# First MLP of an attention + two-MLP kernel: input products of the last 1536 tokens as Strassen blocks

### Which function is being tuned?

```python
# attention: B, H, S, D = 4, 8, 576, 64, causal, with a bias from running sums of s
x = attention(q, k, v, s)            # reshaped to 2304 tokens x 512
# first MLP: w1, w2 are 512 x 1024, w3 1024 x 1024, w_out 1024 x 512
a = x @ w1
b = x @ w2
x = ((a * b) @ w3) @ w_out
# second MLP
h = x @ w_in                         # 512 x 1024
solu = h * softmax(h)
out = (layer_norm(solu) * g_ln) @ w_out2
```

### What was edited?

The first two tiles of 384 tokens stay as they were ("plain"). The last 1536 tokens go in two passes of 768 (two token tiles). In each pass, a chunk takes a 2 x 2 block product: two f tiles (f and f+4) by two halves of the 512 inputs, times two halves of the inputs by two token tiles. It forms the four result blocks from seven block products in place of eight (Winograd's form of Strassen's scheme), eight chunks a pass (four pairs of f tiles, each for `w1` and `w2`). A block product is six matmuls of 384 columns.

- POOL makes four sums of weight blocks for each chunk, splits the seven operands into high and low parts, and SyncE's queue stores them to DRAM (`wx_dram`). They come back during the products through a ring of four buffers, two products in each, once for each pass.
- VectorE makes four sums of activation blocks for each pass; ScalarE and VectorE split the seven operands.
- The products land in eight PSUM banks in turn; ScalarE copies two of each seven, VectorE adds them up to the four blocks. After the odd chunk (`w2`) VectorE multiplies the two results, and both engines split them.
- The weights of the second MLP are split by POOL during the passes, stored in DRAM (`w2_dram`), and loaded after the last input product. Before, only the output weights of the second MLP went through DRAM.

Core of the diff:

```diff
-TILES = TOK // NT
+PLAIN = 2
+WTILES = (TOK - PLAIN * NT) // (2 * NT)
+WCH = FT
+OPS = 7
+STEPS = OPS * WCH
+BANKS = 8
+RING = 4
+A21, A11, S2, S1, S3, A12, S4, A22 = range(8)
+B11, T2, T1, T3, B21, B22, T4 = range(7)
+F_ORDER = [f for f in range(FT) if f % (FT // 2) != FT // 2 - 1] + [FT // 2 - 1, FT - 1]
...
+        with ExitStack() as ph:
+            xs_hi = sb(ph, "xs_hi", [P, OPS, 2, NT], f32r)
+            with ExitStack() as pr:
+                ts = sb(pr, "ts", [P, OPS, 2, NT])
+            xs_lo = sb(ph, "xs_lo", [P, OPS, 2, NT], f32r)
+            ring = sb(ph, "ring", [P, RING, 2, 2, 256], f32r)
+            whi = sb(ph, "whi", [P, 1, CHUNK], f32r)
+            s1 = sb(ph, "s1", [P, NT])
...
+            def load_wx(c):
+                if c == 0:
+                    e.wait_ge(wlo_ready, NWA)
+                else:
+                    e.wait_ge(wxlo_ready, c)
+                f, w = divmod(c, 2)
+                for g, first, step in ((f, A11, A12 - A11), (f + FT // 2, A21, A22 - A21)):
+                    src = w12[g, :, DM * w:DM * w + DM].rearrange("p (k n) -> p k n", k=2)
+                    e.dma_start(blocks[:, first:first + step + 1:step, :], src).then_inc(wx_loaded, 16)
+
+            def store_wx(c):
+                e.wait_ge(wxlo_ready, c + 1)
+                e.dma_start(wx_dram[:, OPS * c:OPS * c + OPS], wx_out[:, :, :, :].bitcast(f32)).then_inc(wx_stored, 16)
+
+            def load_ring(w, q):
+                n = STEPS // 2 * w + q
+                if w == 0:
+                    e.wait_ge(wx_stored, 16 * ((2 * q + 1) // OPS + 1))
+                since(e, prod_done, 2 * (n - RING) + 2)
+                e.dma_start(ring[:, n % RING, :, :, :].bitcast(f32), wx_dram[:, 2 * q:2 * q + 2])\
+                    .then_inc(ring_loaded[n % RING], 16)
...
+            load_wx(0)
+            load_wx(1)
+            store_wx(0)
+            load_wx(2)
+            store_wx(1)
+            e.wait_ge(x_ready, PAIRS)
+            for m in range(NWO):
+                src = w3o_dram[:, :, m * P:(m + 1) * P]
+                e.dma_start(wo_raw[:, m, :].rearrange("p (k n) -> p k n", n=P), src).then_inc(wo_loaded[m], 16)
+            for c in range(2, WCH - 1):
+                load_wx(c + 1)
+                store_wx(c)
+            e.wait_ge(ab_mm, FT * PLAIN)
+            for q in range(RING):
+                load_ring(0, q)
+            store_wx(WCH - 1)
+            for q in range(RING, STEPS // 2):
+                load_ring(0, q)
+                if q == 10:
+                    load_w2(0)
+                if q == 17:
+                    load_w2(1)
+                    store_w2(0)
+            for q in range(RING):
+                load_ring(1, q)
+            for m in range(2, 6):
+                e.wait_ge(x2_mm, KT * PLAIN + 2 * (m - 2) + 1)
+                store_w2(m - 1)
+                load_w2(m)
+            for q in range(RING, STEPS // 2):
+                load_ring(1, q)
+                if q == 8 or q == 15:
...
+            e.wait_ge(w2_stored, 32 * (NWI + NWG))
+            e.wait_ge(prod_done, STEPS * WTILES)
+            e.wait_ge(abwlo_ready, 2 * FT * WTILES)
+            for m in range(NWI + NWG):
                 for part, w in enumerate((wb_hi, wb_lo)):
...
+            def combine(c):
+
+                def block(n):
+                    return blocks[:, n:n + 1, :]
+
+                e.wait_ge(wx_loaded, 32 * (c + 1))
+                e.tensor_tensor(block(S1), block(A21), block(A22), ALU.add).then_inc(wx_step, 1)
+                e.tensor_tensor(block(S3), block(A11), block(A21), ALU.subtract).then_inc(wx_step, 1)
+                e.wait_ge(wx_step, 4 * c + 1)
+                e.tensor_tensor(block(S2), block(S1), block(A11), ALU.subtract).then_inc(wx_step, 1)
+                e.wait_ge(wx_step, 4 * c + 3)
+                e.tensor_tensor(block(S4), block(A12), block(S2), ALU.subtract).then_inc(wx_step, 1)
+                e.wait_ge(wx_step, 4 * c + 4)
+                if c == 0:
+                    e.wait_ge(pv_all, PAIRS - 1)
+                    e.wait_ge(nmax_ready[NU - 1], PAIRS)
+                since(e, wx_stored, 16 * c)
+                x, hi, lo = blocks[:, A11:, :], wx_out[:, :, 0, :], wx_out[:, :, 1, :]
+                e.tensor_scalar(hi, x, 1.0, 1.0, ALU.mult, ALU.mult).then_inc(wxhi_ready, 1)
+                e.wait_ge(wxhi_ready, c + 1)
+                e.tensor_tensor(lo, x, hi.bitcast(f32), ALU.subtract).then_inc(wxlo_ready, 1)
...
-            e.wait_ge(x_ready, PAIRS)
-            for n in range(NWA, NWA + NWO):
-                split_w(n)
+            for c in range(2):
+                combine(c)
+            for m in range(NWO):
+                split_wo(m)
+            for c in range(2, WCH):
...
-            with e.Fori(1, TILES - 1) as n:
-                mlp1(n)
-
...
+            mlp1(1)
+
+            read = (s1_copied, u2_ready, s5_copied, u3_ready, c11_ready, t3_ready, c21_ready)
+
+            def w_product(w, s):
+
+                g, (c, i) = STEPS * w + s, divmod(s, OPS)
+                if c == 0:
+                    e.wait_ge(xslo_ready, OPS * w + i + 1)
+                if g % 2 == 0:
+                    e.wait_ge(ring_loaded[g // 2 % RING], 16 * (g // 2 // RING + 1))
+                if s < BANKS:
+                    if w > 0:
+                        e.wait_ge(x2_ready, KT * PLAIN + 2 * KT * (w - 1) + s + 1)
+                    elif s < 4:
+                        e.wait_ge(ab_ready, FT * PLAIN)
+                    else:
+                        e.wait_ge(x2_ready, KT * (PLAIN - 1) + s - 3)
+                else:
+                    c_old, i_old = divmod(s - BANKS, OPS)
+                    e.wait_ge(read[i_old], WCH * w + c_old + 1)
+                x = ring[:, g // 2 % RING, g % 2, :, :]
+                for k in range(2):
+                    ws = slice(P * k, P * k + P)
+                    for t, (part, y) in enumerate(((0, xs_hi), (0, xs_lo), (1, xs_hi))):
+                        mm = e.matmul(ps[:, bank(c, i), 0:NT], x[:, part, ws], y[:, i, k, :],
+                                      start=(k == 0 and t == 0), stop=(k == 1 and t == 2))
+                mm.then_inc(prod_done, 1)
+
+            def w_out(w, g):
+
+                m, j = divmod(g, 2)
+                if w == WTILES - 1 and g >= 4:
+                    e.wait_ge(x2_ready, KT * PLAIN + 2 * KT * w + g - 3)
+                else:
+                    c_old, i_old = divmod(STEPS - BANKS + w_bank(w, g), OPS)
+                    e.wait_ge(read[i_old], WCH * w + c_old + 1)
+                for n, f in enumerate(F_ORDER):
+                    if g == 0:
+                        e.wait_ge(abwlo_ready, 2 * FT * w + 4 * (f % (FT // 2)) + (1 if f < FT // 2 else 4))
+                    for t, (x, part) in enumerate(((wo_hi, 0), (wo_hi, 1), (wo_lo, 0))):
+                        mm = e.matmul(ps[:, w_bank(w, g), 0:NT], x[:, m, f * P:(f + 1) * P], abw(f, j, part),
+                                      start=(n == 0 and t == 0), stop=(n == FT - 1 and t == 2))
+                mm.then_inc(x2_mm, 1)
+
+            for w in range(WTILES):
+                for s in range(STEPS):
+                    w_product(w, s)
+                if w < WTILES - 1:
+                    for g in range(2 * KT):
+                        w_out(w, g)
 
             def h_rows(n):
                 e.wait_ge(ylo_ready, n + 1)
                 since(e, solu_ready, n)
...
+            def xs_split(w):
+
+                if w == 0:
+                    e.wait_ge(ab_mm, FT * PLAIN)
+                else:
+                    e.wait_ge(prod_done, STEPS * w)
+                direct = {B11: (0, 0), B21: (1, 0), B22: (1, 1)}
+                for i in (B11, T2, T1, T3, B21, B22, T4):
+                    if i in direct:
+                        x = xblock(w, *direct[i])
+                    else:
+                        x = ts[:, i, :, :]
+                        e.wait_ge(xs_step, 4 * w + (4 if i == T4 else 3))
+                    e.activation(xs_hi[:, i, :, :], x, ACT.Copy).then_inc(xshi_ready, 1)
...
+            def w_chunk(w, c):
+
+                n, first = WCH * w + c, STEPS * w + OPS * c
+                e.wait_ge(prod_done, first + 1)
+                since(e, c11_ready, n)
+                e.activation(s1[:, :], ps[:, bank(c, 0), 0:NT], ACT.Copy).then_inc(s1_copied, 1)
+                e.wait_ge(prod_done, first + 3)
+                since(e, t3_ready, n)
+                e.activation(s5[:, :], ps[:, bank(c, 2), 0:NT], ACT.Copy).then_inc(s5_copied, 1)
+                if c % 2 == 0:
+                    return
+                if n == 1:
+                    e.wait_ge(wx_stored, 16 * WCH)
+                for q, (i, j, b) in enumerate(AB):
+                    f = c // 2 + FT // 2 * i
+                    e.wait_ge(abw_ready, 2 * n - 2 + q + 1)
+                    e.activation(abw(f, j, 0), b_blk[:, b, :], ACT.Copy).then_inc(abwhi_ready, 1)
...
+            def w_chunk(w, c):
+
```

(237 more changed lines are left out.)

14 lines of the change are left out of this document (3 added, 11 removed).

### What does the profiler show before the change?

One profiled execution on the slowest core, in us unless ns is written; L12 is line 12 of the kernel. 1 busy time (PEld: TensorE's weight loads), 2 busy tenths in 40 slices (PEclk: granted clock), 3 DMA queues, 4 the chain that ended last, 5 costly groups with the idle time before them and its releaser, 6 DMA issues.

```text
span 733.7 us, 12743 instructions
## 1 busy us (share of the span) xinstructions
PE 728.5 (99%) x4790; PEld 666.1 (91%) x4790; DVE 349.4 (48%) x782; ACT 289.9 (40%) x639; POOL 219.1 (30%) x192
## 2 busy tenths in 40 slices
PE   9999999999999999999999999999999999999998
PEld 8878888888899999999999999999988888888886
DVE  5647777777762403212212123024666566565653
ACT  5348778877872312212212122123322222222321
POOL 4847999999930990000000000000000000000000
PEclk9999999999999999999999999999999999999999
DMA  9799887787530364000000000005000000000001
GB/s 258 220 216 283 195 208 194 194 209 178 128 98 1 115 229 173 0 1 0 0 0 0 0 0 0 0 1 205 24 15 21 22 29 14 29 14 29 14 29 44
DMA packets 27787, 62.21 MB, mean 85 GB/s; under 512 B 5360, under 2 KB 13552, under 8 KB 27248
## 3 DMA queue, kind: packets, MB, share of 16 engines
q1 hardware_dynamic: 27760, 61.86, 30.0%
HBM read 45.38 MB, written 11.75 MB: 78 GB/s over the span
## 4 chain that ended last, share of the span: by engine, by line
PE 99%; ACT 0%; DVE 0%; issue 0%; POOL 0%; POOLq 0%
PE ps L698 27%; PE ps L761 14%; PE ps L816 13%; PE ps L790 13%; PE ps L623 6%; PE ps L655 5%; PE ps L548 5%; PE ps L597 3%; PE ps L598 3%; PE ps L799 2%; PE ps L668 1%; PE ps L606 1%; PE ps L605 1%; PE ps L676 1%; PE ps L532 1%; PE ps L544 0%
## 5 line engine op out<-in xcount | busy, mean ns | idle before, releaser
L522 POOL TENSOR_TENSOR st<-st,mhalf 128x1 f32<-128x1 f32 x18 | 9.9, 551 | 433.1 <-DVE st L1206 433.1
L698 PE MATMUL ps<-x_hi,wa_hi 128*128 128x384 f32 x384 | 128.7, 335 | 0.2 <-issue 0.2
L698 PE MATMUL ps<-x_hi,wa_lo 128*128 128x384 f32 x384 | 128.3, 334 | 0.0
L698 PE MATMUL ps<-x_lo,wa_hi 128*128 128x384 f32 x384 | 128.3, 334 | 0.0
L1128 DVE TENSOR_TENSOR ab<-a_sb,ps 128x384 f32<-128x384 f32 x48 | 26.6, 555 | 187.8 <-ACT a_sb L907 187.8
L874 ACT ACTIVATE prob<-prob,nmax 128x128 f32<-128x128 f32 (+2 forms) x144 | 83.0, 578 | 12.6 <-DVE nmax L1093 12.6
L907 ACT ACTIVATE a_sb<-ps 128x384 f32<-128x384 f32 x48 | 23.6, 492 | 124.9 <-PE ps L698 124.9
L698 PEld LDWEIGHTS ps<-x_hi,wa_hi 128*128 128x128 f32 x384 | 72.1, 188 | 0.5 <-issue 0.4
L698 PEld LDWEIGHTS ps<-x_lo,wa_hi 128*128 128x128 f32 x384 | 72.1, 188 | 0.0
L698 PEld LDWEIGHTS ps<-x_hi,wa_lo 128*128 128x128 f32 x384 | 72.1, 188 | 0.0
L761 PE MATMUL ps<-ab_hi,wo_lo 128*128 128x384 f32 x192 | 64.2, 334 | 0.0
(11 more groups left out here) (132 smaller groups left out, 1465.0 us busy)
## 6 DMA issues: line engine op xcount, KB each, us to landing
qraw<-qT SPq DMA_DIRECT2D x32, 288.0 KB, 4.4
kraw<-kT SPq DMA_DIRECT2D x32, 288.0 KB, 4.5
kb<-kst SPq DMA_DIRECT2D x16, 288.0 KB
out<-osb SPq DMA_DIRECT2D x18, 256.0 KB, 2.0
vv<-v_main SPq DMA_DIRECT2D x16, 256.0 KB, 4.5
raw<-w SPq DMA_DIRECT2D x8, 512.0 KB, 6.9
gw_dram<-gw_split SPq DMA_DIRECT2D x4, 1024.0 KB, 4.8
w_two<-w3T SPq DMA_DIRECT2D x5, 512.0 KB, 4.3
```

Of the source, the lines that this page charges most:

```text
L698: mm = e.matmul(o, x[:, f, ws], y[:, k, :], start=(k == 0 and t == 0), stop=(k == KT - 1 and t == 2))
```

### What were the times without the change?

| what | value |
|---|---|
| median of 3 runs | 736.96 us (736.31 to 738.27) |
| profiled execution | 735.37 us, span 733.7 us |
| TensorE busy | 728.5 us (99% of the span) |
| VectorE busy | 349.4 us (48%) |
| ScalarE busy | 289.9 us (40%) |
| POOL busy | 219.1 us (30%) |
| DMA | 62.21 MB, mean 85 GB/s |
| granted TensorE clock | 1.00 |

### Did it help?

The edit cost 4.1% of the run time.

The kernel with the change took 768.34 us (764.48 to 769.60, 4 runs) against 737.62 us before: 1.041 times as long (95% interval 1.0375 to 1.0451). The forecast was 743 us; the direction was right, the time far outside the range. The profiled execution took 769.60 us, its span is 767.8 us.

What follows compares the result with a forecast made beforehand. The prediction took TensorE to bound the kernel where the change acts. Its terms, -16.5 (saving), +16 (late start), +4.4 (output products' wait) and +2 (late ring loads), summed to +6 us: 743 us, range 730 to 753 us.

Steps and rivals of the forecast that it cites:

- the late start: Start of the changed products: TensorE idles 11 us until the first ring load lands, then 5 us more; 16 us added.
- late ring loads: Ring of weight operands during the products: loads arriving late add 2 us, a flat allowance.
- The saving: TensorE's input products of the four changed tiles, 132 us: seven block products in place of eight take away 16.5 us.
- the output products' wait: After each pass's last chunk VectorE runs on, so the output products wait about 2.2 us, twice; 4.4 us added.
- the chain on POOL: Eight weight combinations from 209.2 us, each 9 us of work and 4.4 us waiting for its load, ending near 335 us.
- combination 7: Seventh of eight weight combinations on POOL: ends near 322 us; only then is the first ring load issued, landing at 329 us.
- the first stop: TensorE before the changed products: ready at 318.2 us, first ring load landing at 329 us, so 11 us idle.
- a second: TensorE after the ring's first eight products, 8.3 us: the next load follows the eighth weight combination, 5 us more idle.
- the period: Time per weight combination on POOL: 9 us of work plus 4.4 us waiting for its load, 13.4 us.

### Why the forecast had the direction and not the size

**Main cause.** The block products do save what they should: with the weight sums made once and the second MLP's weight traffic taken out of the passes, a pass takes 58.24 us and the kernel 723.7 us, 12.7 us under the kernel before. The change loses 31.5 us to weight sums that come too late: with one weight combination (POOL's four sums and split for one chunk) in place of eight the kernel took 736.8 us, against 768.3 us. It loses another 13.1 us to the second MLP's weights on the DMA engines beside a ring of four slots (736.8 against 723.7 us).

**What failed.** The forecast named these two costs and made both too small: 16 us for the late start, where the runs showed 31.5 us, and 2 us for late ring loads, where they showed 13.1 us. It put the slower clock after a stop at nothing; the runs showed 9.6 us of it in the two passes, contained in these figures. The saving less the output products' wait, -12.1 us by the forecast, was right: without the two costs the kernel came out 12.7 us under the kernel before. The direction came out right because the costs named are the ones that outweighed the saving; by the forecast's own sizes it hung on 6 us.

**The saving (right).** Predicted 16.5 us; two passes of 58.24 us in place of 132 us are 15.5 us.

**The late start (mechanism right, term too small).** The forecast had the chain on POOL and the queue that issues the first ring load only behind combination 7, at 11 us for the first stop and 5 us for a second. Measured: 24.1 us, then 2.5 us. Combination 7 ended at 334.2 us, not 322, for three reasons:

- the period was 14.3 us, not 13.4: a combination waits for its load (4.1 us) and also for the store of the one before (1.4 us), which the sum left out (the work itself took 8.8 us, near the forecast's 9, though its rows add up to 8.4: a sum of 256 columns took 0.73 us and not 0.6);
- the output weights of the first MLP, queued behind a load and a 1792 KB store, reached POOL at 249.3 us, and the third combination ended at 274.2 us where the forecast's chain gives 268;
- one combination took 16.9 us, while VectorE worked on operands in SBUF.

The first ring load then took 8.8 us to arrive (forecast 7), behind 2.3 MB issued just before. Changing the queue's order made the products start at 318.8 us, but gave back only 12 us (756.5 us): TensorE stopped again for 17.2 us, because results could not be written before the last weight sum had left the buffer whose SBUF they share. So the order was part of it, and the rest was POOL's chain together with that buffer; the shared buffer was in no term of the forecast, and no run parts it from the chain.

The two stops are 26.6 of the 31.5 us. Between the profiled executions with eight combinations and with one, pass 1 differs by 5.5 us (70.2 and 64.8 us, the second stop among them) and pass 2 by 3.3 us (67.8 and 64.5 us), though all sums are made before pass 2. In pass 2, 1.9 us of that is more waiting for the ring and 1.4 us more busy time at a lower clock (0.95 and 0.97). Why is open; executions of the changed kernel alone scatter by 5 us.

**Late ring loads (the term that failed by the largest factor).** The forecast added 2 us without working them out. A load took 5.2 us in the median and up to 10.2 us, and the ring gave it about three pairs of products, 6.2 us; the second MLP's weights, 12 MB in 512 KB pieces, shared the engines. Measured against passes of 58.24 us, the two passes of the changed kernel lost 21.5 us (12.0 and 9.5): 11.9 us of waiting for the ring, of which 2.5 us is the second stop counted above, and 9.6 us of busy time at a lower clock. The windows of the kernel after show it around one stop, and what follows it:

```profile
core 0: us, PE busy (x) PEld busy (x) DVE busy (x) ACT busy (x) POOL busy (x), PEclk, DMA share, GB/s
...
384.00:388.00 4.00, 3.15 (x18) 2.83 (x17) 3.81 (x8) 1.04 (x3) 0.00 (x0) 1.00 0.91 329
388.00:392.00 4.00, 1.38 (x8) 1.06 (x7) 0.55 (x1) 0.49 (x1) 0.85 (x1) 1.00 1.03 419
392.00:396.00 4.00, 3.68 (x12) 3.68 (x13) 0.55 (x1) 0.00 (x0) 2.56 (x2) 0.57 0.46 182
396.00:400.00 4.00, 4.00 (x25) 4.00 (x24) 2.20 (x5) 0.61 (x2) 0.00 (x0) 1.00 0.60 148
```

The DMA engines are full (419 GB/s), TensorE starves, and when the data is there it runs at a granted clock of 0.57. The forecast priced no clock at all; in the two passes the mean clock was 0.93 and 0.95. The Trainium skill, "TensorE: Matmul & The Clock Gate", section "HAM oscillation", describes the pattern: waits for DMA between stretches of matmuls make the next stretch begin at the low clock; the trace agrees at this stop, with 12 matmuls in 4 us there against 25 at the full clock. Not every such stop was followed by a low clock (below). With eight slots of one product in the same space the kernel took 754.1 us, 14 us less, with the same bytes: the loads' latency against the ring's depth and piece size counts for most of it. That the engines fill up for some microseconds at a time is shown too, so both count.

**The output products' wait (right).** Predicted 2.2 us twice; the two output stages show 1.3 us of waiting each, and the one between the passes takes 34.9 us against 33.2 us for two of the old ones, 1.7 us.

**Sum.** First stop 24.1, passes 21.5, output stages 3.0 (1.7 and 1.3), saving -15.5: 33.1 us; besides, TensorE reached the changed stage 1.9 us later. The spans of the two profiled executions differ by 34.1 us, so some 1 us the other way is not accounted for. The medians differ by 30.7 us.

### What carries over to other kernels?

Before saving products on the bound engine, follow the new operands back to where they are made, and add up that chain with every wait for a buffer (load and store), its place in the queue, and the buffers that share its memory. A ring is deep enough if its lookahead covers the worst landing time under all traffic of that stage, not the median of a quiet one: against a lookahead of 6.2 us, landings of at most 5.9 us (without the second MLP's weight traffic) cost no wait, landings of up to 10.2 us did. Smaller pieces in the same space are cheap depth. A stop of the bound engine can cost more than its length: after some of the stops here, not after all, the clock was slow.

### What did the runs show of the hardware?

**The clock after short stops.** After a stop of 2.45 us (of the kernel after, ending at 471.05 us) the clock was low, as after the stop of 24.1 us:

```profile
324.00:328.00 4.00, 0.00 (x0) 0.00 (x0) 0.00 (x0) 0.00 (x0) 2.81 (x4) 0.51 0.76 323
...
344.00:348.00 4.00, 3.43 (x11) 3.46 (x12) 0.00 (x0) 0.49 (x1) 3.92 (x2) 0.50 0.79 324
...
471.00:475.00 4.00, 3.96 (x14) 3.96 (x15) 1.63 (x2) 0.00 (x0) 3.83 (x3) 0.59 0.57 230
```

0.50 is the lower of the two levels, 1.2 of 2.4 GHz; in the kernel before, without such stops, the mean clock was 1.00. The length of a stop does not decide it alone. With the queue's order changed, stops of 2.78 and 2.86 us in pass 2 were followed by the full clock, and the mean clock of that pass was 1.00 where the kernel after, with stops of 2.45 and 2.52 us, had 0.95. The first 2 us after a stop, with that order and then in the kernel after:

```profile
457.53:459.53 2.00, 2.00 (x11) 2.00 (x12) 0.62 (x2) 0.00 (x0) 1.83 (x3) 1.00 0.66 268
...
471.05:473.05 2.00, 2.00 (x6) 2.00 (x7) 0.00 (x0) 0.00 (x0) 1.83 (x3) 0.50 0.96 387
```

What makes the difference no run shows.

**POOL and VectorE slow each other down.** In the kernel after, POOL's sum of 256 columns took 0.72 us at 324 us and twice that while VectorE split the activations:

```profile
308.36 1.45 POOL L586 TENSOR_TENSOR raw<-raw 128x256 f32<-128x256 f32 x1
```

VectorE's split of 128x768 took 0.95 us at least, 4.8 us at most. With one weight combination and without the second MLP's weight traffic POOL did nothing in that stretch or in the passes, and all 14 of these splits took 950 to 958 ns:

```profile
L1434 DVE TENSOR_TENSOR xs_lo<-ts,xs_hi x8: 950/950/952, 310.2 to 392.0; 128x768 fp32r<-128x768 f32 x8
L1434 DVE TENSOR_TENSOR xs_lo<-xT,xs_hi x6: 950/951/958, 309.3 to 391.2; 128x768 fp32r<-128x768 f32 x6
```

In the kernel before, VectorE's product of one SBUF and one PSUM operand took 553 to 556 ns in all 48 cases, while its subtraction of two SBUF operands ranged from 557 to 2732 ns. The Trainium skill, "GPSIMD Engine Reference", section "1. Specifications", has the two engines share SBUF interfaces, with contention for VectorE instructions of two SBUF inputs; these rows agree. On the critical chain it shows in the one combination of 16.9 us, 2.5 us over its neighbours of 14.4 us.

**DMA rate.** With one core at work the engines moved up to 419 GB/s over 4 us at a share of 1.03. The Trainium skill, "DMA: Bandwidth & Descriptors", section "Specifications", gives 435 GB/s as the ceiling on the SBUF side; the trace stays just under it.
